# Expert-gate logits by stationary gate weights in four column groups, and gate rounds placed two per stage

**Trace summary.** How to read it: one execution, slowest core, us unless ns; L and a number is a source line. 1 busy time by engine, 2 the same in 40 slices (tenths; PEclk the granted TensorE clock), 3 DMA queues, 4 the chain that set the end, 5 groups by cost and what they waited for, 6 DMA issues and landing times.

```text
span 1803.9 us, 23728 instructions
## 1 busy us (share of the span) xinstructions
PE 1781.1 (99%) x8312; PEld 1478.7 (82%) x8312; DVE 1163.4 (64%) x1636; ACT 579.9 (32%) x898; POOL 745.4 (41%) x433
## 2 busy tenths in 40 slices
PE   8999999999999999999999999999999999999999
PEld 5888888887788888888888888788888888888887
DVE  6656665636885556666666566766666666667665
ACT  6434344422222222222222223322223222322221
POOL 4200001634344444444444455645545454554541
PEclk9899999999999999999999999999999999999999
DMA  6101110001011111111111111211111111111111
GB/s 239 47 1 47 35 35 0 12 24 47 25 46 47 47 47 47 47 47 47 47 36 46 37 44 47 100 56 62 47 47 47 58 58 47 47 47 61 55 47 58
DMA packets 28618, 89.19 MB, mean 49 GB/s; under 512 B 5152, under 2 KB 5152, under 8 KB 27808
## 3 DMA queue, kind: packets, MB, share of 16 engines
q1 hardware_dynamic: 28576, 88.63, 14.4%
HBM read 84.16 MB, written 4.46 MB: 49 GB/s over the span
## 4 chain that ended last, share of the span: by engine, by line
PE 95%; DVE 3%; ACT 1%; issue 1%; DMA 0%; POOL 0%; SPq 0%; DVEq 0%; ACTq 0%; POOLq 0%
PE bank L1383 13%; PE bank L1385 13%; PE bank L1384 13%; PE bank L1370 11%; PE bank L1371 11%; PE bank L1372 11%; PE bank L1338 3%; PE bank L1339 3%; PE bank L1340 3%; PE bank L1324 1%; PE bank L1323 1%; PE bank L1322 1%; PE bank L1278 1%; PE bank L1400 1%; PE bank L1311 1%; PE bank L1402 1%
## 5 line engine op out<-in xcount | busy, mean ns | idle before, releaser
L1095 DVE SCALAR_TENSOR_TENSOR yacc<-bank,gate_now,yacc 128x512 f32<-128x512 f32 x500 | 375.0, 751 | 249.3 <-PE bank L1385 248.4
L520 POOL TENSOR_TENSOR experts_w_even<-experts_w_even_whole,experts_w_even 128x1024 fp32r<-128x1024 f32 x96 | 231.5, 2411 | 274.3 <-ACT experts_w_even L797 237.8
L520 POOL TENSOR_TENSOR experts_w_odd<-experts_w_odd_whole,experts_w_odd 128x1024 fp32r<-128x1024 f32 x96 | 230.9, 2405 | 220.5 <-ACT experts_w_odd L797 166.7
L811 ACT ACTIVATE experts_hidden<-experts_hidden_whole 128x512 fp32r<-128x512 f32 x192 | 121.4, 632 | 562.0 <-DVE experts_hidden_whole L1147 293.1
L520 POOL TENSOR_TENSOR experts_w_even_whole<-experts_w_even_whole 128x256 f32<-128x256 f32 (+1 forms) x96 | 102.1, 1064 | 340.7 <-DMA experts_w_even_whole<-e 335.7
L1120 DVE SCALAR_TENSOR_TENSOR experts_hidden<-experts_hidden_whole,experts_hidden 128x512 fp32r<-128x512 f32 x192 | 224.8, 1171 | 0.8 <-ACT experts_hidden L811 0.7
L1383 PE MATMUL bank<-experts_w_even,experts_hidden 128*128 128x512 f32 x512 | 199.7, 390 | 1.5 <-DVE yacc L1095 1.1
L1383 PE MATMUL bank<-experts_w_odd,experts_hidden 128*128 128x512 f32 x512 | 199.5, 390 | 0.8 <-DVE yacc L1089 0.6
L1385 PE MATMUL bank<-experts_w_even,experts_hidden 128*128 128x512 f32 x512 | 199.3, 389 | 0.0
L1385 PE MATMUL bank<-experts_w_odd,experts_hidden 128*128 128x512 f32 x512 | 199.3, 389 | 0.0
L1384 PE MATMUL bank<-experts_w_even,experts_hidden 128*128 128x512 f32 x512 | 199.2, 389 | 0.0
(11 more groups left out here) (169 smaller groups left out, 3183.6 us busy)
## 6 DMA issues: line engine op xcount, KB each, us to landing
experts_w_even_whole<-e SPq DMA_DIRECT2D x64, 512.0 KB, 3.2
experts_w_odd_whole<-e SPq DMA_DIRECT2D x64, 512.0 KB, 3.2
st<-w SPq DMA_DIRECT2D x32, 256.0 KB, 2.8
xT<-xT SPq DMA_DIRECT2D x8, 512.0 KB, 7.7
xn<-xn SPq DMA_DIRECT2D x4, 1024.0 KB, 6.0
out<-yacc SPq DMA_DIRECT2D x9, 256.0 KB, 2.0
out<-yacc SPq DMA_DIRECT2D x2, 1024.0 KB, 4.6
sT<-sT SPq DMA_DIRECT2D x2, 128.0 KB, 3.5
```

Source lines behind the costliest of these rows:

```text
L520: return nc.gpsimd.tensor_tensor(out, a, b, ALU.subtract)
L811: nc.scalar.activation(hidden(g, i, j, 0), src, ACT.Relu).then_inc(s_hi, 1)
L1095: last = v.scalar_tensor_tensor(yacc[:, t], src[:], gcur[:, i:i + 1], yacc[:, t], ALU.mult, ALU.add)
```

**Old kernel.**

| what | value |
|---|---|
| median of three runs | 1807.38 us (1805.9 to 1807.74) |
| the profiled execution, its own time | 1805.66 us |
| its span in the trace | 1803.9 us |
| PE busy, share of the span | 1781.1 us, 99% |
| DVE busy | 1163.4 us, 64% |
| ACT busy | 579.9 us, 32% |
| POOL busy | 745.4 us, 41% |
| PE's share of the chain that ended last | 95% |
| granted TensorE clock, mean | 0.997 |
| logits' matmuls (L1435) | 136 records, first at 372.4 us, last at 409.7 us |
| scores' matmuls (L1224, fp32, 64 columns of the array each, two in turn) | 32 records, median 644 ns |

**Computes.**

```python
def _moe2_ref(x, w_gate, w1, w2):        # x (2304, 512), w_gate (512, 8)
    logits = x @ w_gate
    logits = logits - logits.max()
    P = np.exp(logits)                   # (2304, 8)
    for _ in range(8):
        P /= P.sum(1, keepdims=True) + 1e-09
        P /= P.sum(0, keepdims=True) + 1e-09
        P *= N / E
    out = np.zeros((N, D), dtype=np.float32)
    for e in range(E):
        h = np.maximum(x @ w1[e], 0.0)
        ye = h @ w2[e]
        out += P[:, e:e + 1] * ye
    return out.astype(np.float32)
```

**Patch.** The gate's weights, 8 columns for each of the four feature tiles, are padded with zeros to 32 columns (`wgz`) and become the stationary operand. For each chunk of 512 tokens four matmuls, one for each feature tile, write 32 partitions each of one bank; nothing is accumulated over the feature tiles. ScalarE copies the bank, TensorE transposes it 128 tokens at a time, and VectorE adds the four parts of each logit with one `reduce_sum` per chunk. All of this lies in the first window. The maximum, the exponential and the rounds begin one window earlier; the rounds stand two to a window instead of three; the column sum of a window's last round stands behind P6 of the next window instead of P1, and the one in its middle behind P4 instead of before it; VectorE's last gate step of a window stands behind `c21` instead of before it.

```diff
@@ -48,13 +48,11 @@
 W21, W11, W12, W22, WT1, WT3, WT2, WT4 = range(8)
 W_OF = (W11, WT2, WT1, WT3, W21, W22, WT4)
 
-
-LOGITS = {(0, 1): (0,), (0, 2): (1, 2), (0, 5): (3,), (0, 6): (4, 5), (0, 7): (6, 7), (0, 10): (TQ - 1,),
-          (1, 1): (8,), (1, 2): (9,), (1, 4): (10,), (1, 5): (11,), (1, 6): (12,), (1, 7): (13,), (1, 9): (14, 15)}
-LAST_LOGIT = 15
-MAX_STEP = (1, 2)
-EXP_WINDOW = 2
-ROUND_OF = {divmod(r + 7, 3): r for r in range(SINKHORN)}
+MAX_STEP = (0, 2)
+EXP_WINDOW = 1
+ROUND_OF = {(1, 1): 0, (1, 2): 1, (2, 0): 2, (2, 2): 3, (3, 0): 4, (3, 2): 5, (4, 0): 6, (4, 2): 7}
+
+LT = P // KT
 
 
 def build(nc, xT_d, xn_d, sT_d, w1_d, w2_d, e1_d, e2_d, wg_d, out_d):
@@ -107,6 +105,8 @@
         hs_f = sb("state_hidden", [P, 2 * P])
         hsT = sb("state_hidden_T", [P, 2, 2, 2, P], f32r)
         ones = sb("ones", [P, P])
+        wgz = sb("gate_weights_and_zeros", [P, KT, LT])
+        lgT = sb("logits_T", [P, 2, S])
         share(end, end)
 
         e1_even = sb_split("experts_w1_even", [P, 2, 8, 2 * P])
...
@@ -611,6 +616,10 @@
                 nc.gpsimd.partition_all_reduce(amax[:], gmax[:], P, RMAX).then_inc(s_amax, 1)
 
             pool.wait_ge(s_dy, KT * DH * DC)
+            nc.gpsimd.memset(wgz[:], 0.0).then_inc(s_wgz, 1)
+            pool.wait_ge(s_wgin, 16)
+            pool.wait_ge(s_wgz, 1)
+            nc.gpsimd.tensor_copy(wgz[:, :, 0:E], wg[:]).then_inc(s_wgc, 1)
             nc.gpsimd.memset(ones[:], 1.0).then_inc(s_ones, 1)
             for g in range(PAIRS):
                 window(0, g, w1=g > 0, w2=g > 0)
@@ -810,6 +819,14 @@
                 src = up_ab[g % 2][:] if (i, j) == (0, 0) else before_relu(g, i, j)
                 nc.scalar.activation(hidden(g, i, j, 0), src, ACT.Relu).then_inc(s_hi, 1)
 
+            def logits_copy(c):
+
+                n = S if c < C else P
+                act.wait_ge(s_lg, c + 1)
+                if c >= 2:
+                    act.wait_ge(s_lgt, c - 1)
+                nc.scalar.copy(lgT[:, c % 2, 0:n], lgpsum[c % 2][:, 0:n]).then_inc(s_lgc, 1)
+
             def logits_exp():
 
                 act.wait_ge(s_shift, 1)
...
@@ -833,9 +851,16 @@
                 split_block(X11)
                 if w1:
                     w1_hi_of(e, g + 1, 0)
+                if logits:
+                    logits_copy(0)
+                    logits_copy(1)
                 if states:
                     act.wait_ge(s_su, n + 1)
                     nc.scalar.activation(hs_f[:], stpsum[:, 0:2 * P], ACT.Relu).then_inc(s_srelu, 1)
+                if logits:
+                    logits_copy(2)
+                    logits_copy(3)
+                    logits_copy(4)
                 if extra:
                     extra()
                 split_block(XS2)
@@ -1020,11 +1045,16 @@
             def by_row(t):
                 return t.unsqueeze(1).broadcast_to([P, E, TQ])
 
+            def logits_add(c):
+
+                n = ST if c < C else 1
+                dve.wait_ge(s_lgt, c + 1)
+                parts = lgtpsum[:, 0:n * P].rearrange("p (t k e) -> p e t k", t=n, k=KT)[:, 0:E]
+                v.reduce_sum(pr[:, :, c * ST:c * ST + n], parts, X_AX).then_inc(s_lgr, 1)
+
             def logits_max():
 
-                dve.wait_ge(s_lg, 1)
-                v.tensor_copy(pr[:], lgpsum[:, 0:TQ * E].rearrange("p (t e) -> p e t", e=E)).then_inc(s_lgr, 1)
-                dve.wait_ge(s_lgr, 1)
+                dve.wait_ge(s_lgr, C + 1)
                 v.reduce_max(gmax[:], pr[:].rearrange("p e t -> p (e t)"), X_AX).then_inc(s_lmax, 1)
 
             def logits_shift():
...
@@ -1134,6 +1165,9 @@
                 dve.wait_ge(s_p1c, n + 1)
                 dve.wait_ge(s_p, NP * n + P6 + 1)
                 v.tensor_tensor(q, other[:], q, ALU.add).then_inc(s_q, 1)
+                if logits:
+                    logits_add(0)
+                    logits_add(1)
                 y(0)
                 split_block(X11)
                 y(1)
@@ -1142,6 +1176,8 @@
                 dve.wait_ge(s_p, NP * n + P5 + 1)
                 dve.wait_ge(s_q, n + 1)
                 v.tensor_tensor(c22, up_c[:], q, ALU.add).then_inc(s_u, 1)
+                if logits:
+                    logits_add(2)
                 dve.wait_ge(s_p, NP * n + P7 + 1)
                 dve.wait_ge(s_u, n + 1)
                 v.tensor_tensor(c22, up_d[:], c22, ALU.add).then_inc(s_c22, 1)
@@ -1149,6 +1185,9 @@
                 y(3)
                 split_block(XS2)
                 relu_lo(1, 1, 1)
+                if logits:
+                    logits_add(3)
+                    logits_add(4)
                 if gates:
                     gate_step(n, 1)
                 relu_lo(0, 0, 2)
@@ -1161,10 +1200,10 @@
                 v.tensor_tensor(c12, up_c[:], q, ALU.add).then_inc(s_c12, 1)
                 y(4)
                 y(5)
+                dve.wait_ge(s_p, NP * n + P4 + 1)
+                v.tensor_tensor(c21, up_d[:], q, ALU.add).then_inc(s_c21, 1)
                 if gates:
                     gate_step(n, 2)
-                dve.wait_ge(s_p, NP * n + P4 + 1)
-                v.tensor_tensor(c21, up_d[:], q, ALU.add).then_inc(s_c21, 1)
                 y(6)
                 relu_lo(0, 1, 3)
                 if after_states:
@@ -1379,6 +1418,9 @@
                 pe.wait_ge(s_lo, 4 * m + (3 if t < ST else 4))
                 if not isinstance(m, int) or m or t >= 2:
                     pe.wait_ge(s_yf, TT * m + t - 1)
+                else:
+                    pe.wait_ge(s_lgc, C + 1)
+                    pe.wait_ge(s_lgr, C + 1)
                 for j in range(2):
                     mm(out[:], he[:, r, 0, j, at], e2w[r][:, 0, j], start=(j == 0), stop=False)
                     mm(out[:], he[:, r, 0, j, at], e2w[r][:, 1, j], start=False, stop=False)
@@ -1418,23 +1460,40 @@
                 if not isinstance(m, int) or m:
                     pe.wait_ge(s_syf, m)
                 else:
-                    pe.wait_ge(s_lgr, 1)
+                    pe.wait_ge(s_lgc, C + 1)
                 for j in range(2):
                     mm(sypsum[:], hsT[:, r, 0, j], e2w[r][:, 0, j], start=(j == 0), stop=False)
                     mm(sypsum[:], hsT[:, r, 0, j], e2w[r][:, 1, j], start=False, stop=False)
                     last = mm(sypsum[:], hsT[:, r, 1, j], e2w[r][:, 0, j], start=False, stop=(j == 1))
                 last.then_inc(s_sy, 1)
 
-            def logits(t):
-
-                c, at = t // ST, t % ST * P
-                if t % ST == 0:
-                    pe.wait_ge(s_dsum, chunk_final(C - 1, 1 if c < C - 1 else KT))
+            def logits_T(c):
+
+                n = S if c < C else P
+                out = lgpsum[c % 2]
+                if c < 2:
+                    pe.wait_ge(s_dsum, chunk_final(C - 1, 2 * c + 1))
+                else:
+                    pe.wait_ge(s_dsum, chunk_final(C - 1))
+                    pe.wait_ge(s_lgc, c - 1)
+                if c == 0:
+                    pe.wait_ge(s_wgc, 1)
                 for k in range(KT):
-                    tile = acc_at(c, k)[:, at:at + P] if c < C else acc_states(k)
-                    last = mm(lgpsum[:, t * E:(t + 1) * E], tile, wg[:, k, :], start=(k == 0), stop=(k == KT - 1))
-                if t == LAST_LOGIT:
-                    last.then_inc(s_lg, 1)
+                    tokens = acc_at(c, k) if c < C else acc_states(k)
+                    last = mm(out[k * LT:(k + 1) * LT, 0:n], wgz[:, k, :], tokens, start=True, stop=True)
+                last.then_inc(s_lg, 1)
+
+            def logits_turn(c):
+
+                pe.wait_ge(s_lgc, c + 1)
+                if c >= 1:
+                    pe.wait_ge(s_lgr, c)
+                else:
+                    pe.wait_ge(s_dsum, chunk_final(C - 1))
+                for t in range(ST if c < C else 1):
+                    at = slice(t * P, (t + 1) * P)
+                    last = nc.tensor.transpose(lgtpsum[:, at], lgT[:, c % 2, at], ident[:])
+                last.then_inc(s_lgt, 1)
 
             def column_sums(n, at):
 
@@ -1452,22 +1511,14 @@
                 if after_states is None:
                     after_states = states
                 a, b = up_ab[g % 2], up_ab[1 - g % 2]
-                done = [0]
 
                 def tokens(which):
                     if ready:
                         ready(which)
 
-                def unit_done():
-                    done[0] += 1
-                    if isinstance(n, int):
-                        for t in LOGITS.get((n, done[0]), ()):
-                            logits(t)
-
                 def y(t):
                     if before:
                         output(n - 1, g - 1, t)
-                    unit_done()
 
                 def gates(m, at):
                     if isinstance(m, int) and (m, at) in ROUND_OF:
@@ -1475,34 +1526,41 @@
 
                 tokens(P1)
                 pe.wait_ge(s_ew1, 2 * n + 1)
-                if first:
-                    pe.wait_ge(s_wgin, 16)
-                else:
```

(40 more changed lines are left out.)

**Predicted.** The prediction took TensorE, busy 99% of the span, to bound the kernel where the change acts. It summed 7.4 + 3.3 - 1 = 9.7 us saved and forecast 1797.7 us, between 1794.5 and 1802.0.

**After the run.** The kernel now needs 0.51% less time.

The kernel after takes 1796.64 us (median of six runs, 1794.48 to 1798.72), the kernel before 1806.38 us beside it. The ratio is 0.9949, with a 95% interval of 0.9939 to 0.996: 9.7 us, 0.5%, faster.

What follows compares the result with a forecast made beforehand.

Steps and rivals of the forecast that it cites:

- the logits: TensorE's queue: 17 token tiles removed, about 15 us, against 7.6 us of chunks, transposes and seams added; net 7.4 us saved.
- that step: Logits' chunks on TensorE: if four column groups run side by side as the scores' two do, a chunk takes about 1.05 us.
- The rounds: Two stretches with TensorE idle 1.58 and 2.65 us: two rounds a window and later column sums return about 3.3 us.
- New waits in the first window: First window, where the new logits lie: TensorE waits anew, above all at the last turn, costing about 1 us.
- the last turn: First window: it waits for VectorE's fourth addition behind a relu, the main part of about 1 us of new waits.
- The strongest way to the other side: Logits' chunks: four groups don't overlap, chunks cost 15.4 us instead of 4.2, first-window waits 3 us; about 1811 us.

**Why the prediction was right.**

It was right in direction and size, 1797.7 us forecast and 1796.64 measured, a gain of 9.7 us in both. That the two agree to 0.1 us is in part luck: by the traces the gain is 11.2 us, and of the parts below one wait did not come and one that nobody had forecast did.

**The main cause is the logits.** They leave PE's queue, which is busy 99% of the span. The forecast was 7.4 us net, from 15 us removed and 7.6 added. With the new logits alone and the rounds left as they were, the kernel took 1798.2 us beside 1805.8, 7.6 us less, and the traces give 7.93 us for the two windows that held the logits. What makes it cheap is that four column groups of the array work at once: a chunk of eight records took 1.00 us, and 3.11 us when each matmul's weights were widened by zeros to the whole array, which cost 10.3 us in all. The forecast had read this off the scores' matmuls, where two groups ran together, and supposed it of four; that step held (1.05 us forecast for a chunk, 1.00 measured). The Trainium skill, "TensorE: Matmul & The Clock Gate", "Why this matters for your kernels", states for small outputs that each slice of 32 PSUM partitions gets its own column group and gives 2.38 times for three tiles; this trace agrees, with 3.1 times for four.

**The rounds: 3.3 us forecast, 3.0 in the traces, by another way.** The forecast took the idle time of PE in the rounds' windows, 4.2 us, and let most of it go. In fact the idle time there went entirely, and 2.87 us of it came up again one window earlier, under the first two rounds. The gain is still 3.0 us because idle time between busy records understates a stop: a matmul's record runs on for 0.39 us while the next could have started 0.23 us after it, so each stop hides about 0.16 us, and the restart is slower (0.31 us to the second matmul). A better ruler is the time from the pair of transposes that turns the state rows in one window to the same pair in the next. In a window without rounds it is 23.48 us, and a column sum adds 0.24. The three windows with waits took 26.04, 26.13 and 26.44 us before, with two, three and three column sums; that is 6.25 us for the stops in them, where the idle time is 4.33. The same three windows now take 23.96 each, two column sums and nothing more, and the window with the new wait takes 27.24, which is 3.28 us for 2.87 of idle time. By the medians the rounds' part is smaller, 1.6 to 2.1 us, and not clear of the runs' noise.

**Why the waits went.** It was not the later places of the column sums: with the change's rounds and the old places the kernel took 1795.65 us, the same within the runs' precision. With three rounds a window again and the later places it took 1804.4 us, 7.8 more than the change, and the stops were back. But that kernel also puts rounds back at the middle one of a window's three steps, so no run tells the number of rounds from the step at which they stand, and the traces speak for the step. In all eight of them every stop of PE over 0.2 us in the rounds stands right behind a round at the middle step. The window of the change that has two rounds, one of them at the middle step, has the longest wait, 2.87 us; its windows with two rounds at the first and the last step have none. The timelines of DVE, POOL and PE in the kernel before show one such round:

```profile
435.60 1.95 DVE L1040 TENSOR_SCALAR rsum<-rsum 128x17 f32<-128x17 f32 x1
437.88 2.13 DVE L1042 TENSOR_TENSOR pr<-pr,rsum 128x136 f32<-128x136 f32 x1
432.31 5.21 POOL L520 TENSOR_TENSOR experts_w_odd<-experts_w_odd_whole,experts_w_odd 128x1024 fp32r<-128x1024 f32 x2
437.48 2.38 POOL L520 TENSOR_TENSOR experts_w_even<-experts_w_even_whole,experts_w_even 128x1024 fp32r<-128x1024 f32 x1
440.44 0.36 PE L1446 MATMUL bank<-csum,ones 128*128 128x8 f32 x2 [1.26 <-issue]
```

A round has three short operations of this kind on VectorE, all of whose tensors lie in SBUF: one addition and two products, 24 in all. In the kernel before, 20 of them took 0.17 to 0.30 us, with no instruction of GpSimd under way when they began. The other four took 1.95 to 2.17 us. All four lie in the three rounds at the middle step, began while GpSimd worked on 1024 elements, and ended 0.03 to 0.16 us after it. So the change gains at the rounds by taking them off the step where GpSimd is at work; this is read from the traces, and no run tested it.

**New waits in the first window: 1 us forecast, none found.** The step that failed is the one that supposed the last turn to wait for VectorE's fourth addition. An addition takes 0.29 us, less than half the 0.69 us of VectorE's operations on 512 columns, and PE has no gap in this window. **The first round's wait in the next window, 3.3 us over its neighbours, was not forecast.** It is the one round that the change leaves at the middle step. The timeline of DVE in the kernel after shows how it comes about:

```profile
402.49 2.28 DVE L1151 SCALAR_TENSOR_TENSOR experts_hidden<-experts_hidden_whole,experts_hidden 128x512 fp32r<-128x512 f32 x1
404.69 0.39 DVE L1069 TENSOR_REDUCE rsum<-pr 128x17 f32<-128x136 f32 x1
405.12 1.94 DVE L1070 TENSOR_SCALAR rsum<-rsum 128x17 f32<-128x17 f32 x1
407.09 0.27 DVE L1071 RECIPROCAL rsum<-rsum 128x17 f32<-128x17 f32 x1
407.39 2.13 DVE L1072 TENSOR_TENSOR pr<-pr,rsum 128x136 f32<-128x136 f32 x1
```

and the timeline of POOL over the same time:

```profile
401.81 5.21 POOL L525 TENSOR_TENSOR experts_w_even<-experts_w_even_whole,experts_w_even 128x1024 fp32r<-128x1024 f32 x2
406.98 2.39 POOL L525 TENSOR_TENSOR experts_w_odd<-experts_w_odd_whole,experts_w_odd 128x1024 fp32r<-128x1024 f32 x1
```

An addition of a constant to 17 elements takes 1.94 us, and 0.19 when it comes again at 414.29; it ends at 407.06, where GpSimd's instructions end at 407.02, and the product of 136 elements ends at 409.52, where GpSimd's next ends at 409.37. The Trainium skill, "SBUF — State Buffer", "SBUF: two separate sides", states that VectorE and GpSimd share one pair of ports, which an operation of VectorE with two inputs in SBUF or in a two-port mode needs, and which the one that starts first holds for its whole instruction while the other blocks; the ends above agree with it, and so do the sum and the reciprocal between them, which keep their usual 0.39 and 0.27 us. PE then waited 1.06 us at the column sum and 1.81 at an output. With this one round left out the stretch fell from 27.24 to 23.71 us and the kernel took 1791.1 us. That the ports cause the round's slowness is read from these coinciding ends; no run took GpSimd's work away.

**Median and trace.** The two traces differ by 11.2 us and the medians by 9.7. In its traced execution the kernel after kept a clock of 1.00 behind the new wait, and the stretch took 27.24 us. Two other kernels with nearly the same wait, the one with weights widened to the whole array and the one with the column sums at their old places, lost clock there (0.89 and 0.77 in the two steps of 5 us) and took 28.76 and 28.70. The other five runs of the change have mean clocks of 0.995 to 0.997 against 0.998, and the run with the lowest is the slowest (1798.72 us). A fall of the clock in some of them would account for the 1.5 us; that is argued, not shown.

**The strongest way to the other side** was that four groups don't overlap, at 0.96 us for each matmul, a price that the rows don't show. The kernel with the weights widened to the whole array puts a price on it: 3.11 us for four matmuls, 0.78 each, and about 1805 us in all, level with the kernel before, rather than the 1811 us forecast.

**What to carry to other kernels.**

Where TensorE bounds a kernel and a matmul has few output columns, make the small operand stationary, put its contraction tiles into separate column groups and add the parts afterwards on an idle engine: the eight records took 1.00 us in place of 3.11, and 136 records became 40. Place serial side work of VectorE where it has slack and GpSimd is not in the middle of a long instruction: here operations of 0.18 and 0.30 us became 2 us beside one. Price a stop of TensorE from one fixed unit to the next, not by its idle time. A total that matches can hide two errors that cancel, here a wait that did not come and one that nobody had looked for.

**What the runs showed of the hardware that was not expected.**

The granted clock fell to 0.50 while PE had no idle time at all: with all 17 token tiles of the old logits (8 moving columns each) packed into the first window, it stood at 0.50 to 0.56 from 381 to 391 us and at 0.50 to 0.52 from 396 to 411 us, and the window grew from 14.0 to 22.4 us, 3.2 of which are the four more tiles that it then held. Spread over two windows, the same 136 records ran at a clock of 1.00. The Trainium skill, "TensorE: Matmul & The Clock Gate", "Why this matters for your kernels", speaks of idle gaps between bursts as what lowers the clock; in this trace there was none, and it fell with small matmuls filling the queue.

Behind waits in the rounds the clock fell too: to 0.69 over the following 5 us behind a gap of 1.73 us in the kernel with three rounds a window, and to 0.77 behind one of 2.86 us in the kernel with the column sums at their old places, but not behind the gaps of 1.06 and 1.81 us in the traced execution of the change, nor behind those of 0.32 to 1.26 us in the kernel before. What decides between them these runs don't show.
